# Values products of an attention pair: grouped across step borders

## The edit

In each pair's five steps with values products, the two parts of a step stood behind the scores and ahead of the units. Now they stand behind the units in the first and third of these steps, and ahead of the scores in the second, fourth and fifth. The parts of the first and second step, and those of the third and fourth, thereby follow one another directly. Nothing else differs; every semaphore wait is as before.

```diff
-N_PV = 2 * (MAIN + 1)
+PV_LAST = {0: [0, 1], 2: [4, 5]}
+PV_FIRST = {1: [2, 3], 3: [6, 7], 4: [8, 9]}
...
             for s in range(STEPS):
+                for at, parts in PV_FIRST.items():
+                    if pair_at(s, LAG_PV + at) is not None:
+                        for part in parts:
+                            values_of(pair_at(s, LAG_PV + at), part)
                 if tile_at(s) is not None:
                     scores_of(tile_at(s))
-                for k in range(N_PV):
-                    if pair_at(s, LAG_PV + k // 2) is not None:
-                        values_of(pair_at(s, LAG_PV + k // 2), k)
                 for ck, kind, x, i in units_at(s):
                     unit(ck, kind, x, i)
                 for i, jt in product_at(s):
                     product(i, jt)
+                for at, parts in PV_LAST.items():
+                    if pair_at(s, LAG_PV + at) is not None:
+                        for part in parts:
+                            values_of(pair_at(s, LAG_PV + at), part)
```

## The program it belongs to

```python
scores = scale * np.matmul(q, k.transpose(0, 1, 3, 2))        # 4 x 8 heads, 576 x 576, head width 64
thresh = np.max(scores, axis=-1, keepdims=True) - tau
scores = np.where(scores >= thresh, scores, -1000000000.0)
attn = np.exp(scores - np.max(scores, axis=-1, keepdims=True))
attn = attn / (np.sum(attn, axis=-1, keepdims=True) + 1e-09)
x = np.matmul(attn, v)                       # then 2304 tokens x 512
h = x @ w_in                                 # 512 x 2048
g = np.maximum(h, 0.0) + alpha * np.minimum(h, 0.0)
x = g @ w_out                                # 2048 x 512
out = ((x @ w1) * (x @ w2)) @ w3 @ w_out2    # width 1024, then 512
```

## Baseline

| what | before |
|---|---|
| median of three runs | 991.73 us |
| the profiled execution: its own time, and the span of its trace | 985.68 us, 983.5 us |
| TensorE busy, of the span | 950.9 us (97%) |
| VectorE busy, of the span | 656.5 us (67%) |
| granted TensorE clock, mean | 1.00 |
| 300 to 380 us: TensorE, VectorE, ScalarE, GpSimd busy | 79.02, 75.71, 53.67, 56.89 us |
| values products (L785): busy, idle of TensorE before them | 103.4 us, 5.0 us (3.1 until a DMA to `zbuf`) |
| scores (L766): busy, idle before them | 125.5 us, 11.5 us |
| units (L823), operand `xy`: busy, idle before them | 91.3 us, 7.3 us (until VectorE's `g_raw`) |

### Profiler output for the unedited kernel

One profiled execution on the slowest core, in us unless ns is written; L12 is line 12 of the kernel. 1 busy time (PEld: TensorE's weight loads), 2 busy tenths in 40 slices (PEclk: granted clock), 3 DMA queues, 4 the chain that ended last, 5 costly groups with the idle time before them and its releaser, 6 DMA issues.

```text
span 983.5 us, 18138 instructions
## 1 busy us (share of the span) xinstructions
PE 950.9 (97%) x6592; PEld 851.9 (87%) x6592; DVE 656.5 (67%) x1628; ACT 415.5 (42%) x984; POOL 500.5 (51%) x592
## 2 busy tenths in 40 slices
PE   5999979999999999999999999999999999999998
PEld 3555558888887878789999999999999999999998
DVE  5999999899989999714433333334857557546644
ACT  4667677666766675423423232323214113102110
POOL 2669888676767675405534343424536416316322
PEclk9999999999999999999999999999999999999999
DMA  7599896868686867577162222221400200201001
GB/s 267 169 281 321 250 293 188 263 170 244 184 263 172 246 181 212 151 211 283 63 253 97 98 97 97 98 93 53 157 3 10 88 1 19 80 1 37 13 1 49
DMA packets 54648, 141.57 MB, mean 144 GB/s; under 512 B 8480, under 2 KB 23840, under 8 KB 52768
## 3 DMA queue, kind: packets, MB, share of 16 engines
q1 hardware_dynamic: 43568, 107.97, 34.3%
q10 hardware_dynamic: 10992, 32.45, 11.6%
HBM read 72.23 MB, written 25.69 MB: 100 GB/s over the span
## 4 chain that ended last, share of the span: by engine, by line
PE 80%; DVE 9%; DMA 4%; SPq 3%; issue 2%; ACT 1%; ACTq 0%; POOL 0%
PE psum L921 18%; PE psum L823 13%; PE psum L879 12%; PE psum L864 12%; PE psum L933 10%; PE psum L785 8%; PE psum L766 6%; SPq L588 3%; DMA zbuf<-ybuf 3%; DVE nmx L1198 3%; DVE e_ring L1211 2%; DVE g_raw L1244 1%; DMA k_raw<-k 1%; DVE ybuf L1230 1%; DVE raw_a L1304 1%
## 5 line engine op out<-in xcount | busy, mean ns | idle before, releaser
L1422 POOL TENSOR_TENSOR g<-g_raw,g 128x288 fp32r<-128x288 f32 x160 | 132.8, 841 | 218.7 <-ACT g L1067 202.8
L1451 POOL TENSOR_SCALAR e_ring<-e_ring,rden,uni 128x576 f32<-128x576 f32 x144 | 118.8, 825 | 55.3 <-DVE rden L1222 50.1
L766 PE MATMUL psum<-ks,qs 128*128 128x288 f32 x640 | 125.5, 322 | 11.5 <-DVE qs L1187 9.2
L1024 ACT ACTIVATE e_ring<-psum,nmx 128x576 f32<-128x576 f32 x144 | 106.7, 741 | 68.2 <-DVE nmx L1198 67.8
L766 PEld LDWEIGHTS psum<-ks,qs 128*128 128x128 f32 x640 | 95.3, 190 | 35.7 <-issue 29.8
L1063 ACT ACTIVATE g_raw<-psum 128x288 f32<-128x288 f32 x128 | 52.6, 411 | 169.1 <-PE psum L864 158.6
L1198 DVE TENSOR_REDUCE nmx<-psum 128x1 f32<-128x576 f32 x144 | 108.7, 755 | 20.2 <-PE psum L766 19.7
L1244 DVE SCALAR_TENSOR_TENSOR g_raw<-g_raw,beta_sb,psum 128x288 f32<-128x288 f32 x128 | 65.2, 512 | 82.7 <-ACT g_raw L1063 81.8
L1211 DVE SCALAR_TENSOR_TENSOR e_ring<-psum,thr,e_ring 128x576 f32<-128x576 f32 x144 | 114.9, 798 | 2.3 <-ACT e_ring L1024 2.1
L1230 DVE STREAM_TRANSPOSE ybuf<-e_ring 128x576 f32<-128x576 f32 x144 | 110.6, 768 | 0.0
L879 PE MATMUL psum<-g,w_b 128*128 128x288 f32 x768 | 104.6, 295 | 3.9 <-POOL g L1422 3.9
(11 more groups left out here) (91 smaller groups left out, 1383.1 us busy)
## 6 DMA issues: line engine op xcount, KB each, us to landing
zbuf<-ybuf SPq DMA_DIRECT2D x96, 180.0 KB, 4.1
zbuf<-ybuf SPq DMA_DIRECT2D x96, 144.0 KB, 4.3
xy<-xs SPq DMA_DIRECT2D x12, 1152.0 KB, 5.3
raw_a<-weights SPq DMA_DIRECT2D x49, 256.0 KB, 6.4
q_raw<-q ACTq DMA_DIRECT2D x16, 576.0 KB, 5.2
k_raw<-k ACTq DMA_DIRECT2D x15, 576.0 KB, 7.9
xs<-x_hl SPq DMA_DIRECT2D x28, 288.0 KB, 6.3
zbuf<-ybuf ACTq DMA_DIRECT2D x32, 180.0 KB, 5.0
```

The lines of the kernel that those rows point to most:

```text
L766: last = mm(dst, qs[:, par, at:at + P], ks[:, par, part, h, cols], start=(m == 0), stop=(m == 2 * len(terms) - 1))
L1422: sub = lambda out_, a, hi: nc.gpsimd.tensor_tensor(out_, a, hi.bitcast(F32), ALU.subtract)
L1451: nc.gpsimd.tensor_scalar(e, e, rden[:, i:i + 1], uni[:, i:i + 1], ALU.mult, ALU.add)\
```

## Timing with the edit

Run time went up by 1.5%.

| | before | after |
|---|---|---|
| median, runs of the same time on the chip | 990.53 us | 1005.51 us |
| lowest and highest of four runs | 985.40, 993.26 us | 1003.02, 1011.59 us |
| ratio, 95% interval | | 1.015 (1.0111 to 1.0189) |
| profiled execution, and the span of its trace | 985.68, 983.5 us | 1003.02, 1001.0 us |
| mean granted TensorE clock in it | 1.00 | 0.991 |

The change makes the kernel slower by 1.5%, about 15 us. The traced execution of the kernel before is one of its fastest, at a granted clock of 1.00; its other executions had 0.991 to 1.00, and the four of the changed kernel 0.985 to 0.991. One of the executions behind this document, of the experiment that only puts products behind the units, took 4031.42 us and is left out of the ratio given there.

A forecast was written before the change was run, and what follows sets the result against it. It took TensorE and VectorE as both nearly full in the interleaved attention phase. Of 6 to 11 us saved on TensorE, most is waited back for VectorE and 1 to 3 us stay: 990 us, range 982 to 997.

The forecast's parts named there:

- That TensorE saves each time two groups of values products are merged into one: Attention interleaved with feed forward: two changes of values products per pair go, 0.19 to 0.35 us each, 6 to 11 us over 16 pairs.
- That the scores of the second step come 1.0 us later and those of the fourth and fifth 0.7 us: Interleaved attention: these scores stand behind one more group of values products, so they come about 1.0 and 0.7 us later.
- That VectorE enters the later steps at most 0.4 us late, and that what TensorE saves is only waited back, in every second pair: Interleaved pairs: VectorE up to 0.4 us late; TensorE waits for its activation, losing most of the gain; 1 to 3 us stay.
- the prediction's own rows: Trace of the kernel before, second step: scores from 328.06 us, VectorE's minimum at 328.78, right as the scores end.
- The strongest way to the other side that it named: VectorE's late scores shift every pair by 0.35 us, nothing won back: about 6 us, 998 us; over 0.5% slower had 0.23.

## Looking back

### Why the prediction was wrong

The prediction was 990 us (982 to 997) with a small gain; measured were 1005.51 us, 15 us more than the kernel before.

**That TensorE saves each time two groups of values products are merged into one: right.** It put 0.19 us on the way out of values products and up to 0.16 us on the way in, 6 to 11 us in all. The trace shows 0.19 us and 0.14 us, 10.6 us over 32 mergers. The Trainium skill, "TensorEngine Tiling (Array Packing)", Key Properties, says that changing the tiling mode drains TensorE; the trace agrees in so far as each of the two changes costs time, 0.14 and 0.19 us, between the values products, which use half the columns of the array, and the scores and units, which use all of them. How much of this is owed to the data type, which changes at the same places, was not told apart.

**That the scores of the second step come 1.0 us later and those of the fourth and fifth 0.7 us: right, and a little too small.** Over nine pairs of the interleaved phase they started 1.1, 0.9 and 0.9 us later, counted from the first step's scores. Only the first of these delays made VectorE wait longer. Its wait for the second step's scores grew from 0.35 to 1.57 us per pair; when it came for the fourth's and fifth's it was itself about as late as they were.

**That VectorE enters the later steps at most 0.4 us late, and that what TensorE saves is only waited back, in every second pair: this step failed.** The 0.4 us had no working behind it, and the prediction's own rows pointed to more: VectorE took the second step's minimum just as the scores ended, so scores that are 1.0 us late make it 1.0 us late. Measured over nine pairs, it took the minima of the third, fourth and fifth step 1.0 us later than before. Short waits later in the pair swallowed little. VectorE was busy 75.71 of 80 us before, and over these nine pairs its waits for the second step's scores rose by 10.9 us, while its waits in the other steps fell by 3.0 us. The nine pairs became 8.4 us longer, 0.9 us each. TensorE, which no longer had VectorE's activations in time, waited 13.7 us for them, 4.4 us before. And that in every pair, not in every second one: ahead of the units that read `g` too (0.92 us), where it had never waited.

**The strongest way to the other side that it named: the right mechanism, too small.** It said that VectorE's late scores shift every pair by 0.35 us with nothing won back, 998 us in all. With the late scores alone, without mergers, a pair took 1.3 us more, and the kernel 1008.68 us. With the mergers' saving the loss was 0.9 us per pair.

**The early pairs were put at nothing of their own.** There VectorE is as full (busy 76.40 of 80 us between 60 and 140 us), and a wait of TensorE for the transposed blocks that DMAs move now has three parts of values products and then the scores behind it. VectorE once stood 5.19 us for scores after TensorE had waited 4.17 us for the blocks. With the change in pairs 0 to 4 alone the kernel lost 6.5 us, with it in pairs 5 to 15 alone 6.6 us, so about half of the loss is one that the prediction had no term for.

The main cause of the 15 us is thus shown: the values products that were put ahead of the scores. Two runs carry this. The same late scores without mergers cost 1.77%, and as many mergers, placed behind the scores, made the kernel 0.9% faster, 980.95 us. How it costs is shown for the interleaved pairs, about half of the loss: the scores are late for a VectorE that has no time to spare. With the minimum taken over a quarter of the keys, so that VectorE has slack, nine of these pairs took 227.8 us in the changed order and 230.1 us in the old one, and the whole kernel 983.42 and 982.74 us.

For the early pairs the way is open. In the traces with the lighter minimum the changed order still reached the end of the first six pairs 8.8 us later, with 10.6 us of waits for moved blocks against 2.0 us, and with a lower clock. How the early pairs' 6.5 us divide between late scores as such, the wait for moved blocks and the clock was not told apart; with only the first merger in these pairs the kernel lost 2.8 us.

### What to carry to other kernels

When two engines are both nearly full, look at what stands ahead of the product that feeds the other one, and not at the sum of either's work. Group the matmuls that use the array in the same way, but where the fed engine has no slack, put the group behind the feeding product and not ahead of it. An engine at 95% of a stretch swallowed little here, 3.0 of 10.9 us: count a wait that is forced on it as nearly the kernel's own. And look for the first late product of a round; here the second and third delay behind it made VectorE wait no longer.

### What the chip showed unexpectedly

TensorE's clock fell while the changed order ran, though TensorE was busy 95% of the span. Windows of 5 us (span, TensorE busy, granted clock, DMA share, GB/s), around the wait of 4.17 us:

```profile
105.00:110.00 5.00, 1.03 (x9) 1.00 1.02 359
110.00:115.00 5.00, 5.00 (x20) 0.66 0.32 113
```

After a stretch in which TensorE worked 1.03 of 5 us, it was granted 0.66 on average, that is for a part of the window 1.2 in place of 2.4 GHz, just when the delayed scores were due: four of their entries then took 1.33 us, otherwise 0.80 us. The Trainium skill, "TensorE: Matmul & The Clock Gate", Part 1, puts an idle array at 1.2 GHz, and this agrees. A shorter wait was once followed by the same: TensorE stood 1.84 us for VectorE until 310.53 us, and its mean clock from 310 to 315 us was 0.66. The lower clock is a part of the loss and not its main cause. A mean of 0.991 over the span can account for at most 0.9% of TensorE's work, by estimate 9 us, so it isn't small against 15 us. But at the same mean clock of 0.991 two executions of the kernel before took 993.22 and 996.37 us, and two of the changed kernel 1003.02 and 1003.19 us: about 8 us lie between them at an equal clock. With the late scores alone, nine interleaved pairs took 11.6 us longer at a clock of 1.00 in both traces. How much of the rest the clock itself costs, and how much the longer waits that come ahead of it, was not told apart.
